# The last step of a gated MLP taken by token halves, and the output products of its last two steps taken tile by tile

## The diff under test

The last step (step 35 of 0 to 35) makes gate and value in two halves of 256 tokens, 24 matmuls of 256 columns for each half: the first half in banks 0 and 1, the second in banks 6 and 7. Sigmoid, product, high part and low part of that step go by the same halves. The output products of step 34 are no longer made as one block ahead of those of step 35; both follow the last gate and value, and go tile by tile: for each tile three matmuls of step 34, then three of step 35. The number of products and their sums are the same. `to_out` loses its special case for the last step.

```diff
--- before.py
+++ after.py
@@ -948,7 +948,12 @@
                     two_steps(NF // 2 - 1)
             mlp_step(TG * NF - 2, 0, ahead=False)
             o_weights(TG * NF - 2, 0)
-            mlp_step(TG * NF - 1, 1, ahead=False)
+            for half in range(2):
+                cols = slice(256 * half, 256 * half + 256)
+                act.wait_ge(gv_made, 2 * TG * NF - 1 + 2 * half)
+                act.activation(sig[1][:, cols], bank[(0, 6)[half]][:, 0:256], ACT.Sigmoid).then_inc(sig_ready, 1)
+                act.wait_ge(hid_ready, TG * NF + half)
+                copy(hid_hi[1][:, cols], hid[1][:, cols]).then_inc(hid_hi_ready, 1)
             out_copy(TG - 1)
             for i in range(4):
                 act.wait_ge(out_stored[i], 16 * TG)
@@ -1297,18 +1302,44 @@
                                          stop=(kk == KD - 1))
                     last.then_inc(gv_made, 1)
 
-            def to_out(n, u, start=False, stop=False, final=False):
+            def out_rows(t, u, start=False, stop=False):
+                rows = slice(t * P, (t + 1) * P)
+                pe.matmul(bank[2 + t][:, :], hid_hi[u][:, rows], w_hi[u][2][:, :], start=start, stop=False)
+                pe.matmul(bank[2 + t][:, :], hid_hi[u][:, rows], w_lo[u][2][:, :], start=False, stop=False)
+                return pe.matmul(bank[2 + t][:, :], hid_lo[u][:, rows], w_hi[u][2][:, :], start=False, stop=stop)
+
+            def to_out(n, u, start=False, stop=False):
                 pe.wait_ge(hid_lo_ready, n + 1)
                 pe.wait_ge(o_lo, n + 1)
                 for t in range(4):
-                    rows = slice(t * P, (t + 1) * P)
-                    pe.matmul(bank[2 + t][:, :], hid_hi[u][:, rows], w_hi[u][2][:, :], start=start, stop=False)
-                    pe.matmul(bank[2 + t][:, :], hid_hi[u][:, rows], w_lo[u][2][:, :], start=False, stop=False)
-                    last = pe.matmul(bank[2 + t][:, :], hid_lo[u][:, rows], w_hi[u][2][:, :], start=False, stop=stop)
-                    if final:
-                        last.then_inc(o_last, 1)
-                if not final:
-                    last.then_inc(o_step, 1)
+                    last = out_rows(t, u, start, stop)
+                last.then_inc(o_step, 1)
+
+            def last_gate_value():
+
+                pe.wait_ge(gv_lo, 2 * TG * NF)
+                for half in range(2):
+                    for w in range(2):
+                        if not half:
+
+                            pe.wait_ge((sig_ready, hid_ready)[w], TG * NF - 1)
+                        o = bank[6 * half + w][:, 0:256]
+                        for kk in range(KD):
+                            cols = slice(kk * P, (kk + 1) * P)
+                            toks = slice(256 * half, 256 * half + 256)
+                            pe.matmul(o, w_hi[1][w][:, cols], x2_hi[:, TG - 1, kk, toks], start=(kk == 0), stop=False)
+                            pe.matmul(o, w_hi[1][w][:, cols], x2_lo[:, TG - 1, kk, toks], start=False, stop=False)
+                            last = pe.matmul(o, w_lo[1][w][:, cols], x2_hi[:, TG - 1, kk, toks], start=False, stop=(kk == KD - 1))
+                        last.then_inc(gv_made, 1)
+
+            def last_out():
+
+                pe.wait_ge(hid_lo_ready, TG * NF - 1)
+                pe.wait_ge(o_lo, TG * NF)
+                for t in range(4):
+                    out_rows(t, 0)
+                    pe.wait_ge(hid_lo_ready, TG * NF + t // 2)
+                    out_rows(t, 1, stop=True).then_inc(o_last, 1)
 
             prepare_first()
             down(blocks - 1, pe.value_load(table[0:1, bass.ds(T_KTH + blocks - 1, 1)], min_val=0, max_val=E - 1))
@@ -1342,10 +1373,13 @@
                     two_steps(j)
                 if tg + 1 < TG:
                     prepare(tg + 1, (2, 3))
-                two_steps(NF // 2 - 1)
                 if tg + 1 < TG:
+                    two_steps(NF // 2 - 1)
                     pe.wait_ge(x2_lo_ready, (tg + 2) * KD)
-            to_out(TG * NF - 1, 1, stop=True, final=True)
+            gate_value(TG - 1, TG * NF - 2, 0)
+            to_out(TG * NF - 3, 1)
+            last_gate_value()
+            last_out()
 
         @block.vector
         def _(dve):
@@ -1787,7 +1821,14 @@
                     two_steps(NF // 2 - 1)
             mlp_step(TG * NF - 2, 0, ahead=False)
             split_o(1, TG * NF - 1)
-            mlp_step(TG * NF - 1, 1, ahead=False)
+            for half in range(2):
+                cols = slice(256 * half, 256 * half + 256)
+                dve.wait_ge(sig_ready, TG * NF + half)
+                dve.wait_ge(gv_made, 2 * TG * NF + 2 * half)
+                dve.tensor_tensor(hid[1][:, cols], bank[(1, 7)[half]][:, 0:256], sig[1][:, cols], ALU.mult).then_inc(hid_ready, 1)
+                dve.wait_ge(hid_hi_ready, TG * NF + half)
+                dve.tensor_tensor(hid_lo[1][:, cols], hid[1][:, cols], hid_hi[1][:, cols].bitcast(F32), ALU.subtract)\
+                    .then_inc(hid_lo_ready, 1)
             out_copy(TG - 1)
```

## What the kernel has to compute

```python
def _attn_ref(q, k, v):
    # each query sees keys nearer than 16 and block maxima of k / block means of v (blocks of 32)
    ...
    a = np.exp(scores_all)
    a = a / (np.sum(a, axis=-1, keepdims=True) + 1e-09)
    return np.matmul(a, v_all).astype(np.float32)

def _moe_ref(x, w_gate, w_output_gate, w1, w2):
    logits = x @ w_gate
    e_idx = np.argmax(logits, axis=1)
    ...
    for e in range(E):
        mask = e_idx == e
        h = np.maximum(x[mask] @ w1[e], 0.0)
        ye = h @ w2[e]
        out[mask] = gate_w[mask, None] * eom[mask, e, None] * ye
    return out

def _moe2_ref(x, w_gate, w_val, w_out):          # x: 1536 x 512, d_ff = 1536
    gate = 1.0 / (1.0 + np.exp(-(x @ w_gate)))
    val = x @ w_val
    return (gate * val @ w_out).astype(np.float32)

def reference(**kwargs):
    attn_out = _attn_ref(**attn_kwargs)          # 2 x 8 heads x 768 x 64
    x = attn_out.transpose(0, 2, 1, 3).reshape(1536, 512)
    x = _moe_ref(x=x, **moe_kwargs)              # 8 experts, 512 -> 1024 -> 512
    return _moe2_ref(x=x, **moe2_kwargs)
```

## The kernel as it stood

| what | value |
|---|---|
| time, median of 3 runs | 606.6 us (606.46 to 607.37) |
| the profiled execution: its own time | 606.03 us |
| the profiled execution: span of the trace | 604.4 us |
| TensorE (matmul) busy | 579.2 us, 96% of the span |
| TensorE weight loads busy (they overlap the matmuls) | 493.0 us, 82% |
| VectorE / ScalarE / GpSimd busy | 304.5 / 245.3 / 95.6 us |
| chain that ended last, by engine | PE 83%, DVE 7%, SPq 4%, issue 2%, ACT 2% |
| granted TensorE clock, 591.40 to 597.10 us | 1.00 |
| granted TensorE clock, 600.70 to 604.40 us | 0.50 |

### Its profile

One profiled execution on the slowest core, in us unless ns is written; L12 is line 12 of the kernel. 1 busy time (PEld: TensorE's weight loads), 2 busy tenths in 40 slices (PEclk: granted clock), 3 DMA queues, 4 the chain that ended last, 5 costly groups with the idle time before them and its releaser, 6 DMA issues.

```text
span 604.4 us, 9680 instructions
## 1 busy us (share of the span) xinstructions
PE 579.2 (96%) x3060; PEld 493.0 (82%) x3061; DVE 304.5 (50%) x719; ACT 245.3 (41%) x546; POOL 95.6 (16%) x142
## 2 busy tenths in 40 slices
PE   5899999899799999999999999999999999999995
PEld 4699899798678888888888888888888888888883
DVE  7666568977656236422364433454333544333431
ACT  4666676432255235212333433343333434333331
POOL 5531500981111111111000000001000002000002
PEclk9999999799999999999999999999999999999998
DMA  9795347411645411261052333235333225333201
GB/s 251 170 263 147 91 121 254 163 58 8 230 155 192 172 53 35 104 208 43 28 161 86 102 105 104 73 93 166 105 105 102 86 74 173 106 104 101 73 1 70
DMA packets 100175, 71.54 MB, mean 118 GB/s; under 512 B 36144, under 2 KB 85296, under 8 KB 100144
## 3 DMA queue, kind: packets, MB, share of 16 engines
q1 hardware_dynamic: 96880, 60.59, 33.9%
q0 software_dynamic: 3264, 10.56, 4.9%
HBM read 61.31 MB, written 9.82 MB: 118 GB/s over the span
## 4 chain that ended last, share of the span: by engine, by line
PE 83%; DVE 7%; SPq 4%; issue 2%; ACT 2%; POOL 0%; DMA 0%; POOLq 0%; DVEq 0%; ACTq 0%
PE bank L1294 11%; PE bank L1296 11%; PE bank L1295 11%; PE bank L1307 5%; PE bank L1305 5%; PE bank L1306 5%; PE bank L1189 4%; PE bank L1210 4%; PE bank L1212 3%; PE bank L1191 3%; PE bank L1211 3%; PE bank L1190 3%; PE bank L1001 3%; PE bank L1009 2%; SPq L417 1%
## 5 line engine op out<-in xcount | busy, mean ns | idle before, releaser
L1742 DVE TENSOR_TENSOR hid<-bank,sig 128x512 f32<-128x512 f32 x36 | 24.9, 691 | 138.0 <-PE bank L1296 138.0
L762 ACT ACTIVATE probs<-probs,neg_max 128x184 f32<-128x184 f32 x96 | 42.2, 440 | 38.8 <-DVE neg_max L1417 38.5
L723 POOL DMA_INDIRECT out_dram<-o_sb,out_idx x12 | 11.7, 977 | 286.9 <-ACT o_sb L729 284.2
L1294 PE MATMUL bank<-x_hi,w_hi_g 128*128 128x512 f32 x144 | 56.5, 392 | 0.0
L1296 PE MATMUL bank<-x_hi,w_lo_g 128*128 128x512 f32 x144 | 56.1, 389 | 0.0
L1307 PE MATMUL bank<-w_hi_o,hid_lo 128*128 128x512 f32 x144 | 56.0, 389 | 0.0
L1295 PE MATMUL bank<-x_lo,w_hi_g 128*128 128x512 f32 x144 | 56.0, 389 | 0.0
L1294 PE MATMUL bank<-x_hi,w_hi_v 128*128 128x512 f32 x144 | 56.0, 389 | 0.0
L1295 PE MATMUL bank<-x_lo,w_hi_v 128*128 128x512 f32 x144 | 56.0, 389 | 0.0
L1296 PE MATMUL bank<-x_hi,w_lo_v 128*128 128x512 f32 x144 | 56.0, 389 | 0.0
L1305 PE MATMUL bank<-w_hi_o,hid_hi 128*128 128x512 f32 x144 | 56.0, 389 | 0.0
(11 more groups left out here) (259 smaller groups left out, 1223.3 us busy)
## 6 DMA issues: line engine op xcount, KB each, us to landing
stage_g<-in_moe_w_gate_dram SPq DMA_DIRECT2D x36, 256.0 KB, 3.1
stage_v<-in_moe_w_val_dram SPq DMA_DIRECT2D x36, 256.0 KB, 3.6
stage_o<-in_moe_w_out_dram SPq DMA_DIRECT2D x36, 256.0 KB, 2.6
w_raw<-in_moe_w_dram SPq DMA_DIRECT2D x4, 1024.0 KB, 6.3
w_raw<-in_moe_w_dram SPq DMA_DIRECT2D x2, 2048.0 KB, 11.4
y_tokens<-y_cur POOLq DMA_DIRECT2D x13, 256.0 KB, 2.3
q_in<-in_q_dram SPq DMA_DIRECT2D x12, 256.0 KB, 2.9
k_raw<-in_k_dram SPq DMA_DIRECT2D x16, 192.0 KB, 3.7
```

The lines of the kernel that those rows point to most:

```text
L1294: pe.matmul(bank[w][:, :], w_hi[u][w][:, cols], x2_hi[:, tg, kk, :], start=(kk == 0), stop=False)
```

## Expected

TensorE was taken to set the pace up to the last output matmul, GpSimd's store issue the end behind it. 1.70 us gained less 0.2 us for short matmuls gave 1.5 us: 605.1 us from 606.60 us, range 604.5 to 605.9.

## Timing with the edit

Run time stayed within half a per cent, down by 0.26%.

The changed kernel took 605.02 us (median of 7 runs, 604.29 to 606.09) against 606.60 us before (median of 7, 605.73 to 607.41). The ratio is 0.9974 with a 95% interval of 0.9962 to 0.9985: 1.6 us faster. A second set on another occasion gave 605.25 us against 606.85 us, ratio 0.9972 (0.9963 to 0.9982).

What follows compares the result with a forecast made beforehand.

Steps and rivals of the forecast that it cites:

- the queue of stores on GpSimd: After the last output matmuls: six matmuls a tile, 1.36 us against 1.27 us per store, leave no queue; 1.70 us gained.
- the second half of `hid`: Last step: its multiply, copy and subtraction take about 2.1 us, TensorE has 3.4 us of matmuls ahead; no stall.
- The cost of the halves: Last step's gate and value: 48 matmuls of 256 columns at 0.114 to 0.121 us each cost 0 to 0.35 us.
- the sum: Whole kernel: 1.70 us from the stores less 0.2 us for the short matmuls, 1.5 us gained.
- The way to a slower kernel: Last step: weight load and 256-column matmul don't overlap, 0.22 us each, costing 5.1 us, ending at 610.0 us; slower 0.05.

## Review

### Why the prediction was right

**The cause of the gain (1.6 us in the timed medians, 1.36 us in the trace) is the queue of stores on GpSimd.** Before the change the four output tiles of the last group became ready every 0.68 us, while GpSimd could send a scatter store only every 1.27 us (0.97 us of work, 0.30 us of issue). So the fourth store started 1.97 us after the end of its copy. With six matmuls between tiles in place of three they come 1.36 us apart, and each store starts 0.3 us or less behind its copy. With that order alone, and the products of the last step given the `hid` of the step before so that they waited for nothing, the time fell from 606.85 to 604.91 us, and the trace had the last store 1.69 us earlier. All such distances are counted from the start of the last weight split (VectorE making `w_lo_o`), an instruction in the first matmuls of the last step.

**The size of that gain.** The prediction took the gain from the queue as the start of the last store less the end of its copy and the usual 0.27 us between them: 1.70 us. Measured 1.69 us.

**The halves gain nothing themselves; they keep the gain.** The prediction said that the second half of `hid` would be ready before TensorE came to it, and gave no other worth to the halves. With the halves alone and the output products still in two blocks, one for each step, the kernel took 607.09 us against 606.85 us, and the last store came 0.35 us later. With the output products tile by tile, but gate and value of the last step made for 512 tokens at once, it took 606.89 us, no gain: TensorE had three matmuls to do while multiply, copy and subtraction ran, and lost 1.72 us. In the trace of the changed kernel the multiply, copy and subtraction for the second half began at 593.39 us and ended at 594.72 us with `hid_lo`. That is 1.33 us, where the prediction had bounded it by 2.1 us. The first matmul that uses this half began at 596.55 us, 1.83 us later, and TensorE had no wait. The first half of `hid_lo`, needed after only three output matmuls, isn't in the prediction; it was ready at 591.84 us, ahead of all of them.

**The cost of the halves.** The prediction put it at 0 to 0.35 us and used 0.2 us in the sum. The short matmuls started every 0.120 us, 5.75 us for 48 in place of 5.43 us for 24 of 512 columns, and the last matmul came 0.33 us later. This is the one term that was sized low: it lies at the upper edge of its range. The net in the trace is 1.36 us, not the 1.5 us of the sum; the timed medians differ by 1.58 and 1.60 us with intervals of 0.6 to 0.7 us to either side, so they can't tell the two apart. That the median of 605.02 us lies within 0.1 us of the predicted 605.1 us is partly luck: the 1.36 us of the trace would give 605.2 us.

**The way to a slower kernel** was that weight load and short matmul would not overlap, at 0.22 us each, which would have given 610.0 us. The measured 0.120 us rules it out, though each weight load is shown with 0.19 us: the loads, shown 0.19 us long and started 0.12 us apart, overlap in the trace with each other and with the matmuls. The Trainium skill, page "TensorE: Matmul & The Clock Gate", section "LDWEIGHTS (loading the stationary operand)", puts a load in ns at its columns over 1.2, an estimate of 107 ns for 128 columns. The trace before agrees: eight matmuls of 16 columns in the attention stage, each with its own load, took 0.86 us, 0.108 us each. The section "Back-to-back issue gap" of that page of the Trainium skill lists 262 cycles for 256 columns as the gap of an isolated matmul, an estimate of 109 ns at 2.4 GHz; this trace, a stream of loads and matmuls, has 120 ns, and the measurement decides.

**What the spans hid.** The profiled executions had spans of 604.4 us before and 604.5 us after, and read alone they would say that nothing changed. The gated MLP began at 299.0 us before and at 300.4 us after. In the three kernels that have only parts of the change it began between 298.7 and 299.9 us. In the two profiled executions of the changed kernel it began 1.4 and 1.3 us later than before, against the gain. They were also the slowest of the 7 and of the 10 timed ones, at 606.09 and 605.99 us. The kernel with the halves and the output products in two blocks differs from the changed one only in the order of those products, and its MLP began at 298.7 us, so what the change does ahead of those products isn't enough to bring the late start about; where it comes from stays open. From the MLP's first matmul to the last weight split it was 287.8 us in each of the six traces. From there to the last store it was 12.87 us before and 11.51 and 11.52 us in the two executions of the changed kernel.

### What to carry to other kernels

When the last outputs leave through an engine with a fixed cost for each transfer, compare that cost with the time between finished tiles; if tiles finish faster, order the last products so that they finish at that pace. The last tile is finished no later by it, as the same products come ahead of it. Such an order brings forward the first use of the last intermediate result, and its chain of small operations must then be cut or started earlier, or the wait eats the gain (here 1.72 us of wait against 1.69 us of gain). For a change of 1 to 2 us in 600, measure in the trace from a mark just ahead of the change and leave the total to the timed runs.

### What the runs showed of the hardware

Split-precision matmuls of 256 columns, each with its own weight load, started every 0.120 us (48 in 5.75 us), and those of 512 every 0.227 us (47 in 10.65 us, 585.96 to 596.61 us before the change), both at a granted clock of 1.00. The difference, 0.107 us for 256 columns, is 0.42 ns a column, one column a cycle at 2.4 GHz, which leaves about 13 ns for each matmul at either width. Halving the columns so cost about 13 ns for every matmul added here, 24 x 13 = 0.3 us; whether the weight loads (0.108 us each in the row of 16-column matmuls) have a part in it was not separated.

In the kernel with the tile order but gate and value for 512 tokens at once, TensorE had a wait of 1.56 us. Behind it the 20 matmuls from the start at 594.47 us to that at 599.15 us took 4.68 us, 0.234 us each in place of 0.227 us: 0.14 us more than the wait itself, at a granted clock of 1.00. Most of it is in the first: the next one starts at 594.81 us, 0.34 us behind it. Its weight load starts at 594.47 us as well, so that no matmul ran beside it, and the next load starts at 594.58 us, 0.11 us behind. The 0.11 us more would then be a weight load in the open, which is 0.108 us in the row of 16-column matmuls. That reading was not tested by a run.
